# A fused attention, expert and gated layer kernel: gates sorted and tiles scaled in another order, constants made by GpSimd

## The chip, the core and the metric

The kernel runs on one core of a Trainium2 chip. The metric is the device time of one execution in microseconds (us), the median of several. The core has TensorE (PE in the rows; PEld is its loading of weights), VectorE (DVE), ScalarE (ACT), GpSimd (POOL) and SyncE (SP), which here only starts DMA transfers. Each engine works through its own list in order. They meet at semaphores: an instruction raises one when it is done, another engine waits until it has reached a number.

## What is computed

```python
# attention with decay, in blocks of 64 rows, for each head with its rate lam
intra = ((q @ k.T) * lam ** (i - j) for i >= j) @ v
inter = (q * lam ** (i + 1)) @ state
state = lam ** 64 * state + (k * lam ** (63 - i)).T @ v
x = (intra + inter)                      # 1536 tokens x 512

logits = x @ w_gate + modality_bias[modality_id]
e = argmax(logits); g = softmax(logits)[e]
x = g * (relu(x @ w1[e]) @ w2[e])        # 8 experts, 512 -> 1024 -> 512

h = x @ w_in                             # 512 -> 2048
out = (h * clip(h + 3, 0, 6) / 6) @ w_out
```

All arrays are float32. The two batches have 768 tokens each.

## The kernel before

Attention runs in 16 steps (`NH`), a step being one half of the tokens of one pair of heads of one batch. Step n needs a tile of queries and keys (`qk_in`) and one of keys and values (`kv_in`), four buffers each. TensorE multiplies queries with keys (`scores`, L992), makes the contribution to the state (`state_products`, L1004), the outputs (`outputs`, L1015), the gate's logits (`logits`, L1035) and a transpose to rows of tokens (`token_transposes`, L1089). The loop at L1104 puts scores and state products of step t beside the outputs of step t - 1 and the logits and transposes of step t - 2. VectorE masks the scores (`am`) and updates the states; ScalarE decays the keys (`kd`, L484), copies the outputs and stores rows to DRAM; GpSimd multiplies the queries by powers of lam (`qsT`, L388).

The start makes powers of lam. VectorE builds the mask of heads 0 and 1 by doubling (L657 to L669), from `anti`, an anti-diagonal of ones that comes with lam in one transfer. ScalarE builds rows of powers for the other heads' masks (`powers`, L541), which SP loads back as masks (L293) after `s_pw` has reached 15.

Batch 0 of the tokens is sorted by expert while batch 1 is still in attention. VectorE picks the expert (`expert_choice`), TensorE counts with triangles of ones (`prefix_sums`, L1054), VectorE turns counts into places (`positions`, `lanes`), and TensorE sorts the token numbers (`sort_ids`, L1071) and the gates (`sort_gates`, L1080) by multiplying with one-hot rows. GpSimd cuts the gates in three parts of bfloat16 (`gate_parts`, L406) and gathers the sorted rows from DRAM (`gather(t)`, L427), tile by tile of 128 tokens. VectorE scales each tile by its gates (`gated_rows(t)`, L778). TensorE transposes it (`sorted_transposes(t)`, L1096) into one of two PSUM banks; ScalarE copies it to `x_hi` (L511), VectorE subtracts (`sorted_lo(t)`, L873) to get the rest `x_lo`. Every float32 factor is split into such a pair, and each product is three matmuls.

Then come slots: 400 sorted tokens of one expert. A slot (L1177 on TensorE) has eight tiles j of the hidden width, each with a first product (12 matmuls) and, two tiles later, a second product (12). ScalarE makes `h_hi` and VectorE `h_lo` of each tile; after every second tile both split weights (`w_hi`, `w_lo`, two parts of 128 x 1024). Slots 0 and 1 are written out by hand, because the sorting of batch 1 runs in slot 0 and its tiles 6 to 11 are scaled and transposed in slot 1. `all_slots` (L816) makes the table from which all later slots take their expert and columns: 15 small operations on one partition. SP loads weights four pairs ahead; those of slot 2 and later need the table. `results_lo` (L865) splits the results of a slot. At last the dense layer runs over three groups of 512 tokens.

`keep_warm` (L982) issues matmuls of zeros. Three of them stand ahead of slot 0 (L1204).

Constants are loaded: `cst` (identity and gate weights, 128 KB), `half` (triangle, ones and lane numbers as bfloat16, 96 KB), `lam_c` (anti-diagonal and lam, 99 KB), `tbl` and `row`.

Of the kernel before, what the change touches and what calls it, by code (L numbers as in the profile page):

```python
# [29 lines left out]
def shape_constants(B, S, H, E, F_slot):  # L30

    T = B * S
    n_slots = B * (-(-S // F_slot) + E - 1)
    c = np.zeros((P, T_BIAS), np.float32)
    c[:, T_REV:T_REV + E] = E - np.arange(E)
    c[:, T_COUNT:T_COUNT + S // P] = 1 + np.arange(S // P)
    c[:, T_TILE:T_TILE + S // P] = P * np.arange(S // P)
    c[:, T_TOK:T_TOK + T // P] = P * np.arange(T // P)
    c[:, T_TOK + T // P:T_TOK + 2 * (T // P)] = np.arange(P)[:, None]
    half = np.zeros((P, 3 * P), np.float32)  # L40
    half[:, H_TRI:H_TRI + P] = np.triu(np.ones((P, P)), 1)
    half[:, H_ONE:H_ONE + P] = 1.0
    half[:, H_LANE:H_LANE + P] = np.arange(P) - P
    half = (half.view(np.uint32) >> 16).astype(np.uint16).view(np.int16)
    row = np.concatenate([np.tril(np.ones((E, E))).reshape(-1), np.repeat(np.arange(n_slots), E)])
    return {"tbl": c, "half": half, "row": row.astype(np.float32).reshape(1, -1)}


def build(nc, qk, kv, lam, w1, w2, w_in, w_out, cst_in, tbl_in, half_in, row_in, out):
    B, NPAIR, _, _, _, _ = qk.shape  # L50
# [25 lines left out]
    with ctx:  # L76
# [6 lines left out]

        cst = sb("cst", [P, cst_in.shape[1]])
        ident = cst[:, C_ID:C_ID + P]
        wg = cst[:, C_WG:C_WG + KC * 32].rearrange("p (c e) -> p c e", c=KC)
# [3 lines left out]
        half = sb("half", [P, 3 * P], mybir.dt.int16)  # L90
        tri_b = half[:, H_TRI:H_TRI + P].bitcast(BF16)
        one_b = half[:, H_ONE:H_ONE + P].bitcast(BF16)
        lane_b = half[:, H_LANE:H_LANE + P].bitcast(BF16)
        row = sb("row", [1, row_in.shape[1]])
# [64 lines left out]
        powers = sb("powers", [P, NPAIR, 2 * P], stack=early)  # L159
        lam_c = sb("lam_c", [P, DH + P + NPAIR + 2], stack=early)  # L160
        anti = lam_c[:, 0:DH + P]
        lam_row = lam_c[:, DH + P:DH + P + NPAIR]
        lam_sq = sb("lam_sq", [P, 7, 2], stack=early)
# [23 lines left out]
        s_row = sem("s_row")  # L187
        s_lam = sem("s_lam")
        s_pw = sem("s_pw")
        s_pz = sem("s_pz")  # L190
# [86 lines left out]
        def _(sp):  # L277
# [27 lines left out]
            load_mask(3)  # L305
            sp.dma_start(cst[:, :], cst_in).then_inc(s_cst, 16)
            load_qk(3)
# [64 lines left out]
        def _(pool):  # L372
            pool.memset(zeros[:, :], 0.0).then_inc(s_zero, 1)
            pool.memset(half6[:, :], 0.5).then_inc(s_ini, 1)
            pool.memset(powers[:, :, 0:P - 1], 0.0).then_inc(s_pz, 1)
            pool.memset(powers[:, :, P - 1:P], 1.0).then_inc(s_pz, 1)

            def decayed_queries(n):
                m = n % 2
                pool.wait_ge(s_qk[n % 4], 16 * (n // 4 + 1))  # L380
                if n >= 2:
                    pool.wait_ge(s_o, n - 1)
                if n in (0, 4):
# [50 lines left out]
            for n in range(NH):  # L434
                decayed_queries(n)
                if n in (4, 6):
                    padding(n // 2 - 2)
                if n == 12:
                    token_parts(0)
                if n == 13:  # L440
                    stored_rows(0)
                    gather(0)
                    sorted_gate_parts(0)
                    gather(1)
                    gather(2)
                if n == 14:
                    gather(3)
# [193 lines left out]
        def _(dve):  # L641
# [110 lines left out]
            def lanes(b):  # L752
                if b == 0:
                    dve.wait_ge(s_row, 32)
                for z in range(2):
                    tiles = slice(3 * z, 3 * z + 3)
                    dve.tensor_tensor(in_lane[:, tiles, :], lane_b.unsqueeze(1).to_broadcast([P, 3, P]),
                                      lane[:, tiles].unsqueeze(2).to_broadcast([P, 3, P]), ALU.is_equal)\
                       .then_inc(s_hot, 3)
# [113 lines left out]
            def sorted_lo(t):  # L873
# [105 lines left out]
        def _(pe):  # L979
# [55 lines left out]
            def logits(n):  # L1035
# [18 lines left out]
            def prefix_sums(b):  # L1054
                if b == 0:
                    pe.wait_ge(s_row, 32)
                pe.wait_ge(s_oh, 2 * b + 2)
                ohf = oh[:, :, :].rearrange("p t e -> p (t e)")
                pe.matmul(ps[:, BR, R_CNT:R_CNT + E], one_b, cnt[:, :], start=True, stop=True)
                pe.matmul(ps[:, BR, R_POS:R_POS + NTB * E], tri_b, ohf, start=True, stop=True)  # L1060
                for t in range(1, NTB):
                    pe.matmul(ps[:, BR, R_POS + t * E:R_POS + NTB * E], one_b, ohf[:, 0:(NTB - t) * E],
                              start=False, stop=True, skip_group_check=True)
                pp = ps[:, BR, R_POS:R_POS + NTB * E].rearrange("p (t e) -> p t e", e=E)
                for e in range(1, E):
                    ins = pe.matmul(pp[:, :, e:E], one_b,
                                    cnt[:, 0:E - e].unsqueeze(1).to_broadcast([P, NTB, E - e]),
                                    start=False, stop=True, skip_group_check=True)
                ins.then_inc(s_pre, 1)
# [19 lines left out]
            def token_transposes(n):  # L1089
                if n >= 1:  # L1090
                    pe.wait_ge(s_xo, n)
                for c in range(NCH):
                    ins = pe.transpose(ps[:, BX, c * P:(c + 1) * P], xT[:, n % 2, c * P:(c + 1) * P], ident)  # L1093
                ins.then_inc(s_xt, 1)

            def sorted_transposes(t):  # L1096
# [3 lines left out]
                for c in range(KC):  # L1100
                    ins = pe.transpose(ps[:, TB + t % 2, c * P:(c + 1) * P], rows[:, t % NTB, c * P:(c + 1) * P], ident)  # L1101
                ins.then_inc(s_st_t, 1)

            for t in range(NH + 2):  # L1104
                if t < NH:
# [97 lines left out]

            keep_warm(3, BO)  # L1204
            pe.wait_ge(s_xl, 4)
# [79 lines left out]
```

## Time and profile before

| | us |
|---|---|
| median of 3 executions (487.96 to 488.43) | 488.22 |
| the profiled execution | 488.99 |
| its span, first to last instruction | 487.2 |
| TensorE busy | 473.2 (97%) |
| VectorE busy | 251.1 (52%) |
| ScalarE busy | 204.9 (42%) |
| GpSimd busy | 51.7 (11%) |

The profile is one execution. TensorE is nearly always busy, so what counts is where it is not; the profile's table of 40 slices shows that all of it lies in the first quarter and at the end. There the rows of the timeline tell what the engine waited for, and the same stretch of the other engines what stood in front of that. DMA is busy for most of the first 85 us and moves 132 GB/s over the whole span.

### The profile page before, as it was taken

Reading aid. Unit: us, or ns where it says so; the run is one execution under the profiler, and the core shown is the slowest. Engines: PE = TensorE matmul, PEld = TensorE weight load, DVE = VectorE, ACT = ScalarE, POOL = GpSimd, SP = SyncE. Lnnn points to the kernel's source line nnn. Section 1 sums busy time; section 2 is a strip of 40 time slices with the busy share of each in tenths; the row PEclk is TensorE's granted clock in tenths of the full one; section 3 lists DMA queues with packets and bytes.
Section 4 is the critical chain, followed back from the end, with each engine's and each line's share of the span. In section 5 each row is a group of like instructions: output and inputs, shape, how many; then the busy total and the mean of one; then the engine's idle time right before and its main releaser. Section 6 shows DMA issues by size and latency. Waiting matters only on the chain.

```text
span 487.2 us, 7865 instructions
## 1 busy us (share of the span) xinstructions
PE 473.2 (97%) x2927; PEld 407.6 (84%) x2928; DVE 251.1 (52%) x442; ACT 204.9 (42%) x340; POOL 51.7 (11%) x66
## 2 busy tenths in 40 slices
PE   7999989999999999999999999999999999999994
PEld 4877779998999999998888888888888888888883
DVE  6459777768455344545444444544444545444441
ACT  7445464434444433434344444434434544333431
POOL 2543620060000000000000001100000030000003
PEclk9999999999999999999999999999999999999999
DMA  7999899266224243242222233432222243300002
GB/s 230 309 326 300 263 265 321 89 194 194 87 90 170 86 147 113 97 162 87 87 86 87 86 111 120 175 114 87 87 86 88 86 172 120 125 16 1 1 0 86
DMA packets 46405, 65.22 MB, mean 134 GB/s; under 512 B 2721, under 2 KB 30498, under 8 KB 46370
## 3 DMA queue, kind: packets, MB, share of 16 engines
q1 hardware_dynamic: 37906, 54.92, 33.8%
q0 software_dynamic: 1920, 6.29, 3.9%
q10 hardware_dynamic: 6544, 3.54, 2.4%
q8 instruction: 22, 0.36, 0.3%
q14 instruction: 13, 0.11, 0.1%
HBM read 58.06 MB, written 6.29 MB: 132 GB/s over the span
## 4 chain that ended last, share of the span: by engine, by line
PE 84%; DVE 3%; POOL 1%; issue 1%; ACT 1%; ACTq 0%; POOLq 0%; DVEq 0%
PE ps L1133 14%; PE ps L1165 14%; PE ps L1167 14%; PE ps L1135 14%; PE ps L1134 13%; PE ps L1166 13%; PE ps L1101 1%; DVE w_lo L862 0%; DVE x_lo L869 0%; PE ps L1093 0%; PE ps L1000 0%; PE ps L1031 0%; DVE x_lo L876 0%; POOL rows L430 0%; PE ps L1027 0%
## 5 line engine op out<-in xcount | busy, mean ns | idle before, releaser
L862 DVE TENSOR_TENSOR w_lo<-w_raw,w_hi 128x1024 fp32r<-128x1024 f32 x80 | 94.5, 1222 | 63.6 <-ACT w_hi L526 63.5
L1133 PE MATMUL ps<-x_hi,w_hi 128*128 128x512 f32 (+2 forms) x320 | 120.4, 376 | 0.0
L1135 PE MATMUL ps<-x_hi,w_lo 128*128 128x512 f32 (+2 forms) x320 | 119.2, 372 | 0.0
L1134 PE MATMUL ps<-x_lo,w_hi 128*128 128x512 f32 (+2 forms) x320 | 118.7, 371 | 0.0
L526 ACT ACTIVATE w_hi<-w_raw 128x1024 fp32r<-128x1024 f32 x80 | 80.5, 1052 | 51.4 <-PE ps L1167 50.9
L955 DVE SCALAR_TENSOR_TENSOR stage<-stage,ps 128x512 f32<-128x512 f32 x48 | 33.0, 687 | 101.2 <-ACT stage L619 100.2
L619 ACT ACTIVATE stage<-ps,half 128x512 f32<-128x512 f32 x48 | 33.1, 689 | 117.6 <-PE ps L1135 117.6
L1165 PE MATMUL ps<-w_hi,h_hi 128*128 128x512 f32 x192 | 75.9, 395 | 0.0
L1167 PE MATMUL ps<-w_hi,h_lo 128*128 128x512 f32 x192 | 75.4, 393 | 0.0
L1166 PE MATMUL ps<-w_lo,h_hi 128*128 128x512 f32 x192 | 74.7, 389 | 0.0
L1135 PEld LDWEIGHTS ps<-x_hi,w_lo 128*128 128x128 f32 x320 | 60.0, 188 | 8.3
L1134 PEld LDWEIGHTS ps<-x_lo,w_hi 128*128 128x128 f32 x320 | 60.1, 188 | 8.1
L1133 PEld LDWEIGHTS ps<-x_hi,w_hi 128*128 128x128 f32 x320 | 60.0, 188 | 8.1
L462 POOL DMA_INDIRECT out<-rows,out_ids x12 | 12.8, 1067 | 361.5 <-ACT rows L608 276.0
L1165 PE MATMUL ps<-h_hi,w_hi 128*128 128x400 f32 x128 | 43.8, 342 | 0.0
L1167 PE MATMUL ps<-h_hi,w_lo 128*128 128x400 f32 x128 | 43.8, 342 | 0.0
L1166 PE MATMUL ps<-h_lo,w_hi 128*128 128x400 f32 x128 | 43.7, 342 | 0.0
L1167 PEld LDWEIGHTS ps<-w_hi,h_lo 128*128 128x128 f32 x192 | 36.1, 188 | 8.7
L1166 PEld LDWEIGHTS ps<-w_lo,h_hi 128*128 128x128 f32 x192 | 36.1, 188 | 8.3
L1165 PEld LDWEIGHTS ps<-w_hi,h_hi 128*128 128x128 f32 x192 | 36.0, 188 | 7.6
L576 ACT ACTIVATE h_hi<-ps 128x400 fp32r<-128x400 f32 x32 | 16.1, 504 | 49.8 <-PE ps L1135 49.2
L948 DVE TENSOR_TENSOR h_lo<-stage,h_hi 128x512 fp32r<-128x512 f32 x48 | 32.9, 685 | 0.3
(141 smaller groups left out, 446.9 us busy)
## 6 DMA issues: line engine op xcount, KB each, us to landing
w_raw<-in_moe_w SPq DMA_DIRECT2D x32, 512.0 KB, 4.3
w_raw<-in_moe_w_in SPq DMA_DIRECT2D x24, 512.0 KB, 3.4
w_raw<-in_moe_w_out SPq DMA_DIRECT2D x24, 512.0 KB, 4.8
qk_in<-in_qk SPq DMA_DIRECT2D x16, 384.0 KB, 5.2
kv_in<-in_kv SPq DMA_DIRECT2D x15, 384.0 KB, 5.5
x_scratch<-stage ACTq DMA_DIRECT2D x16, 192.0 KB, 5.0
kv_in<-in_kv ACTq DMA_DIRECT2D x1, 384.0 KB, 3.9
mask<-powers SPq DMA_DIRECT2D x6, 64.0 KB, 5.0
```

The lines of the kernel that those rows point to most:

```text
L526: act.activation(w_hi[p % 2][:, part, :], w_raw[p % 4][:, part, :], ACTF.Copy).then_inc(s_whi, 1)
L576: act.activation(h_hi[:, j % 4, 0:SLOT], ps[:, HB + j % 2, 0:SLOT], ACTF.Relu)\
L619: act.activation(relu6[:, j % 2, :], ps[:, HB + j % 4, :], ACTF.Relu, bias=half6[:, :], scale=SCALE6).then_inc(s_r6, 1)
L862: dve.tensor_tensor(w_lo[p % 2][:, part, :], w_raw[p % 4][:, part, :], w_hi[p % 2][:, part, :].bitcast(F32), ALU.subtract).then_inc(s_wlo, 1)
L948: dve.tensor_tensor(h_lo[:, j % 4, :], gated[:, j % 2, :], h_hi[:, j % 4, :].bitcast(F32), ALU.subtract).then_inc(s_hlo, 1)
L955: dve.scalar_tensor_tensor(gated[:, j % 2, :], relu6[:, j % 2, :], 1.0, ps[:, HB + j % 4, :], ALU.min, ALU.mult).then_inc(s_gt, 1)
L1133: pe.matmul(bank_out, sh_, mh_, start=(z == 0), stop=False)
L1134: pe.matmul(bank_out, sh_, ml_, start=False, stop=False)
L1135: ins = pe.matmul(bank_out, sl_, mh_, start=False, stop=(z == len(pairs) - 1))
L1165: pe.matmul(o, a, mv, start=(j == 0), stop=False)
L1166: pe.matmul(o, a, mvl, start=False, stop=False)
L1167: ins = pe.matmul(o, al, mv, start=False, stop=(j == n_j - 1))
```

## The change

Five edits are made together.

1. `sort_gates(0)` on TensorE moves from the end of iteration 13 into iteration 14, behind `scores(14)`.
2. On VectorE, the scaling of tiles 2 and 3 is interleaved with `sorted_lo(0)` and `sorted_lo(1)`.
3. The three `keep_warm` matmuls ahead of slot 0 are removed.
4. In slot 0, the scaling of tiles 6 and 7 moves to the end of the slot, behind the sorted gates of batch 1; in slot 1 tiles 8 to 11 follow at tiles j = 0 to 3, and `all_slots` stands at j = 4.
5. Identity, anti-diagonal, triangle, ones and lane numbers are no longer loaded. GpSimd makes the anti-diagonal first of all but one memset, the others behind the queries of step 1. `lam` has 3 KB, `wg` 64 KB, and `half` has no transfer.

```diff
             pool.memset(zeros[:, :], 0.0).then_inc(s_zero, 1)
+            pool.memset(anti[:, :], 0.0).then_inc(s_anti, 1)
+            pool.wait_ge(s_anti, 1)
+            pool.affine_select(anti[:, :], anti[:, :], [[1, DH + P]], ALU.not_equal, 1.0, base=-(DH + P - 1),
+                               channel_multiplier=1).then_inc(s_anti, 1)
             pool.memset(half6[:, :], 0.5).then_inc(s_ini, 1)
...
+            def fixed_tables():
+                pool.memset(ident[:, :], 0.0).then_inc(s_id, 1)
+                pool.wait_ge(s_id, 1)
+                pool.affine_select(ident[:, :], ident[:, :], [[-1, P]], ALU.not_equal, 1.0, base=0,
+                                   channel_multiplier=1).then_inc(s_id, 1)
+                pool.memset(one_b[:, :], 1.0).then_inc(s_hb, 1)
+                pool.wait_ge(s_hb, 1)
+                pool.affine_select(tri_b[:, :], one_b[:, :], [[1, P]], ALU.is_gt, 0.0, base=0,
+                                   channel_multiplier=-1).then_inc(s_hb, 1)
+                pool.iota(lane_b[:, :], [[1, P]], base=-P, channel_multiplier=0, allow_small_or_imprecise_dtypes=True)\
+                    .then_inc(s_hb, 1)
...
                 decayed_queries(n)
+                if n == 1:
+                    fixed_tables()
...
             dve.wait_ge(s_pad, 1)
+            dve.wait_ge(s_anti, 2)
             dve.wait_ge(s_lam, 16)
...
+            gated_rows(2)
             sorted_lo(0)
+            gated_rows(3)
             sorted_lo(1)
-            gated_rows(2)
-            gated_rows(3)
...
-                    if index == 1 and j < NTB:
-                        gated_rows(NTB + j)
+                    if index == 1 and j < NTB - 2:
+                        gated_rows(NTB + 2 + j)
+                    if index == 1 and j == NTB - 2:
+                        all_slots()
...
                     if index == 0 and j == 7:
-                        all_slots()
                         sorted_gates(1)
+                        gated_rows(NTB)
+                        gated_rows(NTB + 1)
...
+                    if t == 14:
+                        sort_gates(0)
                     state_products(t)
...
-                if t == 13:
-                    sort_gates(0)
...
-            keep_warm(3, BO)
             pe.wait_ge(s_xl, 4)
             slot(0, SLOT, 0)
```

Line numbers of the changed program are higher by 10 to 15. TensorE at the end of iteration 13, before: L1044 are logits, L1093 the transposes, L1085 the sort of gates, L1000 the next scores, L1011 the state products.

```order
142 L1093 MATMUL ps<-cst,xT 128x128 x3
143 L1085 MATMUL ps<-gate_parts,in_lane 128x6 x18
144 L1000 MATMUL ps<-qk_in 128x128 x6
145 L1011 MATMUL ps<-kv_in,kd 64x64 x6
146 L1027 MATMUL ps<-qsT,st 64x128 x2
```

The same place after the change.

```order
142 L1108 MATMUL ps<-ident,xT 128x128 x3
143 L1014 MATMUL ps<-qk_in 128x128 x6
144 L1100 MATMUL ps<-gate_parts,in_lane 128x6 x18
145 L1025 MATMUL ps<-kv_in,kd 64x64 x6
146 L1041 MATMUL ps<-qsT,st 64x128 x2
```

The scores have moved ahead of the sort. VectorE from the end of slot 0 into slot 1, before: the last rows of `all_slots`, then the sorted gates (L775), `results_lo` (L869), and scaled tiles (L780) between the h_lo (L898).

```order
165 L832 COPY tabf<-s_incl_e 1x1
166 L833 COPY tabf<-s_incl_e 1x1
167 L834 CAST tab<-tabf 1x56
168 L775 COPY gate_sorted<-ps 128x6
169 L869 TENSOR_TENSOR x_lo<-ps,x_hi 128x400 x4
170 L780 TENSOR_SCALAR rows<-rows,gate_sorted 128x512
171 L898 SCALAR_TENSOR_TENSOR h_lo<-ps,h_hi 128x400
172 L780 TENSOR_SCALAR rows<-rows,gate_sorted 128x512
```

The same place after the change, from the split weights of slot 0's last tile (L873).

```order
154 L873 TENSOR_TENSOR w_lo<-w_raw,w_hi 128x1024 x2
155 L786 COPY gate_sorted<-ps 128x6
156 L791 TENSOR_SCALAR rows<-rows,gate_sorted 128x512 x2
157 L880 TENSOR_TENSOR x_lo<-ps,x_hi 128x400 x4
158 L791 TENSOR_SCALAR rows<-rows,gate_sorted 128x512
159 L911 SCALAR_TENSOR_TENSOR h_lo<-ps,h_hi 128x400
160 L791 TENSOR_SCALAR rows<-rows,gate_sorted 128x512
```

The table is gone from here and two scaled tiles have come ahead of `results_lo`. [...]

```order
6 L373 MEMSET zeros 128x512
7 L374 MEMSET half 128x1
8 L375 MEMSET powers 128x4x127
9 L376 MEMSET powers 128x4
10 L388 ISA
11 L388 TENSOR_TENSOR qsT<-qk_in,powers 128x384 x5
```

The same place after the change.

```order
6 L365 MEMSET zeros 128x512
7 L366 MEMSET anti 128x192
8 L368 ISA
9 L368 AFFINE_SELECT anti<-anti 128x192
10 L370 MEMSET half 128x1
11 L371 MEMSET powers 128x4x127
12 L372 MEMSET powers 128x4
13 L384 TENSOR_TENSOR qsT<-qk_in,powers 128x384 x2
```

[...]

## Rows read from the trace of the kernel before

**Rows 1.** Stretches: length, busy us (instructions) by engine, granted clock, DMA share, GB/s.
```profile
0.00:12.00 12.00, 8.96 (x76) 4.93 (x79) 8.38 (x30) 8.91 (x36) 3.21 (x10) 1.00 0.76 230
112.00:116.00 4.00, 2.81 (x17) 2.60 (x17) 4.00 (x8) 2.88 (x4) 0.00 (x0) 1.00 0.64 224
116.00:480.00 364.00, 364.00 (x1711) 315.00 (x1710) 168.52 (x213) 146.76 (x208) 10.51 (x10) 1.00 0.28 97
486.00:487.00 1.00, 0.00 (x0) 0.00 (x0) 0.00 (x0) 0.00 (x0) 0.00 (x0) 0.55 0.00 0
```

**Rows 2.** Timeline, start: start us, us, engine, line, operation, tiles [idle before <-releaser].
```profile
1.21 0.52 POOL L375 MEMSET powers<- 128x508 f32 x1
1.29 4.05 PE L986 MATMUL ps<-zeros 128*128 128x512 bf16 x10 [1.29 <-POOL zeros L373]
3.84 0.16 DVE L662 TENSOR_TENSOR lam_sq<-lam_c 128x2 f32<-128x2 f32 x1 [1.65 <-DMA lam_c<-in_lam]
7.42 0.61 DVE L668 SCALAR_TENSOR_TENSOR mask<-rows,lam_sq 128x128 f32<-128x128 f32 x2
8.13 1.49 ACT L484 ACTIVATE kd<-kv_in,mask 128x192 f32<-128x192 f32 x4
8.21 1.95 POOL L388 TENSOR_TENSOR qsT<-qk_in,powers 128x384 f32<-128x384 f32 x2 [6.44 <-DVE mask L668]
```

**Rows 3.** View of line 388 from 0 to 12 us: durations ns, first and last start.
```profile
L388 POOLq MODIFY_POOL_CONFIG  x2: 8/8/8, 1.7 to 1.7; - x2
```

**Rows 4.** DMA queues from 1.8 to 8.2 us: packets, MB, share.
```profile
q1 hardware_dynamic: 766, 1.84, 81.4%
q10 hardware_dynamic: 144, 0.39, 15.7%
```

**Rows 5.** Timeline of TensorE, state products of step 6.
```profile
27.90 0.57 PE L1011 MATMUL ps<-kv_in,kd 128*64 128x64 f32 x12 [1.20 <-ACT kd L484]
```

**Rows 6.** Timeline of TensorE, sort of gates and scores 14.
```profile
56.08 0.60 PE L1085 MATMUL ps<-gate_parts,in_lane 128*128 128x6 bf16 x18 [1.11 <-POOL gate_parts L419]
56.61 0.94 PE L1000 MATMUL ps<-qk_in 64*128 64x128 f32 x12
```

**Rows 7.** Timelines of VectorE and TensorE, end of attention.
```profile
65.03 1.29 DVE L876 TENSOR_TENSOR x_lo<-ps,x_hi 128x512 fp32r<-128x512 f32 x2 [1.40 <-ACT x_hi L513]
66.24 0.87 DVE L780 TENSOR_SCALAR rows<-rows,gate_sorted 128x512 f32<-128x512 f32 x2
...
66.77 1.09 PE L1101 MATMUL ps<-cst,rows 128*128 128x128 f32 x8 [1.07 <-DVE rows L780]
69.65 0.81 PE L986 MATMUL ps<-zeros 128*128 128x512 bf16 x3
```

**Rows 8.** View of line 346, SP's waits for the gathers: ns, starts.
```profile
L346 SPq EVENT_SEMAPHORE  x2: 17/22/27, 62.4 to 65.3; - x2
```

**Rows 9.** Gathers' landing; timelines of VectorE, ScalarE, GpSimd, SP in slots 0, 1.
```profile
DMA to landing us min/median/max: 3.3/4.0/5.6
...
106.35 0.29 DVE L819 TENSOR_TENSOR g<-row,s_excl_e 1x144 f32<-1x144 f32 x1
110.52 0.18 DVE L834 CAST tab<-tabf 1x56 int32<-1x56 f32 x1
127.64 0.57 DVE L898 SCALAR_TENSOR_TENSOR h_lo<-ps,h_hi 128x400 fp32r<-128x400 f32 x1
...
125.81 0.51 ACT L576 ACTIVATE h_hi<-ps 128x400 fp32r<-128x400 f32 x1
130.57 0.51 ACT L576 ACTIVATE h_hi<-ps 128x400 fp32r<-128x400 f32 x1 [1.56 <-PE ps L1135]
132.80 2.01 ACT L526 ACTIVATE w_hi<-w_raw 128x1024 fp32r<-128x1024 f32 x2 [1.72 <-PE ps L1167]
...
100.85 0.95 POOL L430 DMA_INDIRECT rows<-x_scratch,ids  x1 [0.30 <-issue]
...
112.23 0.37 SPq L338 DMA_DIRECT2D w_raw<-in_moe_w  x1
```

More of the change, by code:

```diff
@@ L39, in shape_constants, with build @@
     c[:, T_TOK + T // P:T_TOK + 2 * (T // P)] = np.arange(P)[:, None]
[L40 to L44, printed above, removed]
     row = np.concatenate([np.tril(np.ones((E, E))).reshape(-1), np.repeat(np.arange(n_slots), E)])
-    return {"tbl": c, "half": half, "row": row.astype(np.float32).reshape(1, -1)}
-def build(nc, qk, kv, lam, w1, w2, w_in, w_out, cst_in, tbl_in, half_in, row_in, out):
+    return {"tbl": c, "row": row.astype(np.float32).reshape(1, -1)}
+def build(nc, qk, kv, lam, w1, w2, w_in, w_out, wg_in, tbl_in, row_in, out):
     B, NPAIR, _, _, _, _ = qk.shape
@@ L81, in sem @@
             return ctx.enter_context(nc.semaphore(name))
-        cst = sb("cst", [P, cst_in.shape[1]])
-        ident = cst[:, C_ID:C_ID + P]
-        wg = cst[:, C_WG:C_WG + KC * 32].rearrange("p (c e) -> p c e", c=KC)
+        ident = sb("ident", [P, P])
+        wg = sb("wg", [P, KC, 32])
         tbl = sb("tbl", [P, tbl_in.shape[1]])
@@ L89, in build @@
         mod_raw = tbl[:, T_MOD:T_MOD + 2 * NT].bitcast(I32).rearrange("p (t w) -> p t w", w=2)
[L90 to L93, printed above, removed]
+        tri_b = sb("tri_b", [P, P], BF16)
+        one_b = sb("one_b", [P, P], BF16)
+        lane_b = sb("lane_b", [P, P], BF16)
         row = sb("row", [1, row_in.shape[1]])
@@ L159, in build @@
         powers = sb("powers", [P, NPAIR, 2 * P], stack=early)
-        lam_c = sb("lam_c", [P, DH + P + NPAIR + 2], stack=early)
-        anti = lam_c[:, 0:DH + P]
-        lam_row = lam_c[:, DH + P:DH + P + NPAIR]
+        lam_c = sb("lam_c", [P, NPAIR + 2], stack=early)
+        lam_row = lam_c[:, 0:NPAIR]
+        anti = sb("anti", [P, DH + P], stack=early)
         lam_sq = sb("lam_sq", [P, 7, 2], stack=early)
@@ L188, in build @@
         s_lam = sem("s_lam")
+        s_anti = sem("s_anti")
+        s_id = sem("s_id")
+        s_hb = sem("s_hb")
         s_pw = sem("s_pw")
@@ L305, in _ @@
             load_mask(3)
-            sp.dma_start(cst[:, :], cst_in).then_inc(s_cst, 16)
+            sp.dma_start(wg[:, :, :], wg_in).then_inc(s_cst, 16)
             load_qk(3)
@@ L753, in lanes @@
                 if b == 0:
[L754 removed]
+                    dve.wait_ge(s_row, 16)
+                    dve.wait_ge(s_hb, 3)
                 for z in range(2):
                     tiles = slice(3 * z, 3 * z + 3)
[L757 removed]
+                    dve.tensor_tensor(in_lane[:, tiles, :], lane_b[:, :].unsqueeze(1).to_broadcast([P, 3, P]),
                                       lane[:, tiles].unsqueeze(2).to_broadcast([P, 3, P]), ALU.is_equal)\
@@ L1055, in prefix_sums @@
                 if b == 0:
-                    pe.wait_ge(s_row, 32)
+                    pe.wait_ge(s_hb, 3)
                 pe.wait_ge(s_oh, 2 * b + 2)
                 ohf = oh[:, :, :].rearrange("p t e -> p (t e)")
-                pe.matmul(ps[:, BR, R_CNT:R_CNT + E], one_b, cnt[:, :], start=True, stop=True)
-                pe.matmul(ps[:, BR, R_POS:R_POS + NTB * E], tri_b, ohf, start=True, stop=True)
+                pe.matmul(ps[:, BR, R_CNT:R_CNT + E], one_b[:, :], cnt[:, :], start=True, stop=True)
+                pe.matmul(ps[:, BR, R_POS:R_POS + NTB * E], tri_b[:, :], ohf, start=True, stop=True)
                 for t in range(1, NTB):
-                    pe.matmul(ps[:, BR, R_POS + t * E:R_POS + NTB * E], one_b, ohf[:, 0:(NTB - t) * E],
+                    pe.matmul(ps[:, BR, R_POS + t * E:R_POS + NTB * E], one_b[:, :], ohf[:, 0:(NTB - t) * E],
                               start=False, stop=True, skip_group_check=True)
@@ L1065, in prefix_sums @@
                 for e in range(1, E):
-                    ins = pe.matmul(pp[:, :, e:E], one_b,
+                    ins = pe.matmul(pp[:, :, e:E], one_b[:, :],
                                     cnt[:, 0:E - e].unsqueeze(1).to_broadcast([P, NTB, E - e]),
@@ L1100, in sorted_transposes @@
                 for c in range(KC):
-                    ins = pe.transpose(ps[:, TB + t % 2, c * P:(c + 1) * P], rows[:, t % NTB, c * P:(c + 1) * P], ident)
+                    ins = pe.transpose(ps[:, TB + t % 2, c * P:(c + 1) * P], rows[:, t % NTB, c * P:(c + 1) * P], ident[:, :])
                 ins.then_inc(s_st_t, 1)
@@ L1265 @@
     lam = np.asarray(inputs["lam"])
-    lam = np.concatenate([np.zeros((P, DH), np.float32), np.eye(P, dtype=np.float32)[::-1],
-                          np.repeat(lam.reshape(H // 2, 2).T, DH, axis=0), np.tile(lam[:2], (P, 1))], axis=1)
+    lam = np.concatenate([np.repeat(lam.reshape(H // 2, 2).T, DH, axis=0), np.tile(lam[:2], (P, 1))], axis=1)
     arrays = {"qk": qk, "kv": kv, "lam": np.ascontiguousarray(lam)}
@@ L1272 @@
     gate[:, :, 0:E] = np.asarray(inputs["moe_w_gate"]).reshape(D // P, P, E).transpose(1, 0, 2)
-    arrays["cst"] = np.concatenate([np.eye(P, dtype=np.float32), gate.reshape(P, -1)], axis=1)
+    arrays["wg"] = gate
     arrays |= shape_constants(B, S, H, E, SLOT_COLUMNS)
```

10 lines of the change are left out of this document (3 added, 7 removed).

## The prediction

> **What bounds the kernel now.** I read the stretches first [rows 1]. From 116 to 480 us TensorE is busy in all of 364.00 us and moves only when its own work changes. It idles before that: 3.0 us in the first 12 and 1.19 us between 112 and 116; single rows add 1.20 us before 27.90 [rows 5], 1.11 before 56.08 [rows 6] and 1.07 before 66.77 [rows 7]. For each I then read who released it. So an edit pays only if it closes one of these gaps or takes work off TensorE ahead of 116 us, and a delay at the start is handed on. The profiled execution took 488.99 us (span 487.2, 1.8 outside), 0.77 above the median of 488.22. I sum on the span and subtract from the median.
>
> **The sort of gates.** At 56.08 TensorE has waited 1.11 us for GpSimd's last gate part [rows 6]. The 12 matmuls of the next scores stood behind it, though they need nothing of it. The row at 56.61 gives them 0.94, of which the last 0.07 overlaps the group behind: 0.87. Now they run in the hole: 54.97 + 0.87 = 55.84, the sort still starts at 56.08 since GpSimd's chain does not move. Gain 0.87.
>
> **The scaled tiles.** VectorE subtracts x_lo for tiles 0 and 1 from 65.03 for 1.29 us, then scales tiles 2 and 3 (0.87 us from 66.24), and TensorE's transposes start at 66.77 after 1.07 us of idleness [rows 7]. Now tile 2 is scaled in VectorE's idle time ahead of 65.03, and x_lo 0 can follow at once, 0.87 earlier than before, at 64.16 to 64.80. But tile 3 is scaled ahead of x_lo 1, and its gather is not moved by TensorE: the queue's wait for four gathers ended at 65.3 [rows 8]. So scaling 65.35 to 65.8, x_lo 1 to 66.45, and the transposes of tile 3, which wait for the PSUM bank that x_lo 1 frees, run 66.5 to 67.05, where they ended at 67.86. Both edits together give 0.81, not 0.87 + 1.07: the late gather takes the place of the wait. Queued behind that wait on VectorE are x_lo 1, the first w_lo and x_lo 2 and 3; by durations of the same rows they end at 69.0, when TensorE has finished its token transposes.
>
> **The three warming matmuls.** They stand at 69.65 for 0.81 us, some 0.16 of it under the end of the token transposes ahead: 0.65 of their own [rows 7]. With them gone slot 0 starts at 69.05 instead of 70.5. Gain 0.6 to 0.65, together 1.42. Their cover, a high clock, is not needed: TensorE stood for 1.19 us between 112 and 116 at a granted clock of 1.00, and is at 0.55 only past 486, some 5 us after its last matmul [rows 1].
>
> **The slot table.** all_slots occupies VectorE from 106.35 to 110.7 [rows 9], ahead of the scaling of tile 6, for which TensorE idles 1.19 us past 112 [rows 1]. Tiles 6 and 7 are now scaled right after the sorted gates, at 106.5. Gathers land 3.3 to 5.6 us after issue and that of tile 7 was issued at 100.85, so both are there or nearly so; they cost two scalings of 0.44 and block nothing. The gap of 1.19 goes, and results_lo, next on VectorE, no longer waits for the table. The table moves into slot 1, ahead of the h_lo of tile 4. That h_lo stood at 127.64 [rows 9], or 125.0 in the new time; after 4.35 us of table it ends at about 129.5. Who waits: TensorE's first product of tile 6. Tiles follow each other by 4.76 us (125.81, 130.57), each with two products of 2.16 us and 0.44 of transposes, so that product begins 2.6 us after the release at 130.5, or 130.5 in the new time. Cover 1.0 us; without it each microsecond more costs one. Also queued behind the table: the weights of slot 2. SP issued them 1.5 us after the table (112.23); now the table ends at 129.0 and SP issues at 130.5, landing about 134. ScalarE splits them at 133.8 before (the second of the pair at 132.80), 131.2 now, and would stand for some 3 us with h_hi of tile 6 behind it, at 136 instead of 133. TensorE reads that tile in its second product at 139.6 (three tiles' work further), so 3 us of cover. Gain 1.19, loss 0.
>
> **Constants made on the chip.** Removed: 64 KB of identity in cst, 96 KB of half, 96 of lam's 99 KB. Only the 64 KB lie ahead of the kv tile of step 6, for whose kd TensorE waits 1.20 us [rows 5]; at 230 GB/s, the mean of the first 12 us [rows 1], they are 0.3 us. lam comes first, in time that SP's later wait leaves free, and half later, where TensorE is full. Added on GpSimd behind step 1: two memsets, two selects and an iota of 128 columns, at 1.0 ns per column by the memset (0.52 for 508) and 2.6 by the two-input operation (0.98 for 384) [rows 2], so 0.6 to 1.7 us. GpSimd is busy in 3.21 of the first 12 us, none of it after step 1's operation ends at 10.16 [rows 1, 2], which hides them; without that cover they would delay step 2's queries by as much. First user is TensorE's logits of step 0, two steps on. Cost 0.
>
> Added ahead of VectorE's doubling: anti, a memset and a select of 192 columns, 0.2 + 0.2 to 0.5 us plus a semaphore, behind zeros; ready near 2.1 to 2.3. VectorE starts at 3.84 today, when lam lands [rows 2]. Also behind anti now: half6, which ScalarE awaits, and powers, which the masks' loads need with ScalarE's last power, near 7; both have over 1 us. lam of 3 KB may land sooner than the 99 KB; no row shows such a load, so between 0 and the 0.9 us in which the doubling would then meet anti and ScalarE's table load. I take 0.3, nearest to the row as it is, and 0.2 of the bytes, since an earlier chain eats some of them: 0.5.
>
> The unknown is GpSimd's code. Its two configuration rows stand at 1.7 us in line 388 [rows 3], ahead of the first two-input operation; in the changed program they stand ahead of the select of anti, on the path. What they start shows no duration. From below: nothing. From above: 6.4 us, as the next operation runs at 8.21. I take a value near nothing, for two reasons. That operation begins 0.18 us after the mask's last row ends at 8.03 (7.42 + 0.61), and ScalarE's kd, released by the same row, at 8.13: GpSimd is 0.08 behind it, as if it had only waited [rows 2]. And between 1.8 and 8.2 us all packets lie on the two rings of data, none on an instruction queue [rows 4]. Neither excludes 6 us, hence the first rival.
>
> [...]
>
> **Sum.** 1.42 + 1.19 + 0.5 = 3.1 us: 488.22 - 3.1 = **485.1**. Range of this case: start 0 to 0.9, tiles 0.6 to 1.1, so 484.3 to 486.2.
>
> **Rival 1, slower: the code load lands on the path.** With up to 6.4 us after 1.5, anti is ready at 8.3 and half6 behind it at 8.4; VectorE starts 4.5 us later than 3.84, and ScalarE's powers, which wait behind half6's consumer, 4.9 later, and kd at 8.13 [rows 2], which TensorE awaits, with them. The 1.20 us hole at 27 us closes, since SP's loads gain on the chain while it stands: 3.7 are left. TensorE would idle from about 8 to 13.9, and after the stop of about 481 to 486 its clock had fallen to 0.55 [rows 1]; matmuls would then take what the first ten did (4.05 us, 0.405 each [rows 2], against 0.27 of the three at 69.65 [rows 7], all 512 wide). If the low level lasts as long again, 1.4 us are lost, and none if it does not fall: 0 to 1.6 more. 3.7 to 5.3 against gains of 2.6: 489.3 to 490.9, taken as 490. It decides at a load of 5.3 us (1.5 until half6 would be missed, 1.2 of the hole, 2.6 of gains), and sooner if the clock falls. For it: the rows exist, and 6.4 us of room. Against: rows 4 and the reaction at 8.21. Chance 0.32.
>
> **Rival 2: a load of 2 to 4.5 us.** Same mechanism: 1.5 and 1.2 us of it are covered, the rest (up to 1.8) comes off the 2.6: 485.6 to 487.4. Chance 0.12.
>
> **Rival 3: the gains are given back at the table.** If the table or the weights behind it are over 1 us later than I count, TensorE stands before tile 6 of slot 1. 1 to 2 us back: 486.1 to 487.1. Chance 0.06.
>
> **Chances.** My case 0.50. Rival 1 0.32 (of it 0.05 within 0.2%), rival 2 0.12 (0.05 within), rival 3 0.06 (0.01 within). Of 0.2%, 0.98 us, is about what a measurement can tell from no change: faster 0.62, same 0.11, slower 0.27. The two main cases lie on both sides, so the range must reach into rival 1: 484.3 to 490.6.
>
> **What the profile would show.** Start of VectorE's doubling: 3.2 to 3.8 in my case, past 8 in rival 1, with GpSimd's select there. The scores ahead of the sort, the sort with at most 0.3 us of idleness before it. Transposes of tile 3 waiting for x_lo 1, and that for a gather. No idleness between 112 and 116; TensorE full in slot 1 past the table, SP's weights for slot 2 near 130. I am wrong if the first 12 us hold over 4 us of idleness, if the clock drops before 20 us, or if a hole stands in slot 1.

## The result and the profile after

| | before | changed |
|---|---|---|
| median of 6 executions, us | 488.33 | 483.78 |
| lowest and highest | 487.96, 489.69 | 483.40, 484.56 |
| the profiled execution | 488.99 | 484.05 |
| its span | 487.2 | 482.3 |

The ratio is 0.9901, with a 95% interval of 0.9885 to 0.9918: faster by 4.5 us where 3.1 were forecast, and 0.5 us below the low end of the range. The changed kernel was run twice more, beside later experiments, at 484.39 and 484.30 us. Over all 18 executions its median is 484.09, that of the 58 executions of the kernel before in all sets 488.49, 4.4 us apart. I use 484.09 as the reference where an experiment's own set held no run of the changed kernel. The changed kernel's own three medians lie 0.6 us apart, so differences of medians below that are weak evidence, and I read the traces beside them.

The same stretches as in [rows 1], the two in which slot 0 begins, and the one with the slot table: length, busy us and number of instructions by engine, granted clock, DMA share, GB/s, of the changed kernel.

```profile
0.00:12.00 12.00, 9.70 (x92) 5.76 (x93) 8.76 (x31) 9.50 (x38) 5.41 (x18) 1.00 0.77 254
64.00:68.00 4.00, 3.77 (x32) 2.97 (x31) 2.84 (x6) 2.41 (x5) 0.00 (x0) 1.00 0.98 236
68.00:72.00 4.00, 3.54 (x24) 3.24 (x22) 3.34 (x5) 3.18 (x6) 0.00 (x0) 1.00 1.03 364
112.00:116.00 4.00, 4.00 (x26) 3.96 (x25) 3.00 (x6) 0.64 (x2) 0.00 (x0) 1.00 0.00 0
116.00:144.00 28.00, 28.00 (x163) 27.84 (x162) 17.68 (x34) 12.48 (x20) 0.00 (x0) 1.00 0.55 185
```

The hole at 112 is gone, and TensorE stays full past the table, which now stands at 122. A new gap of 0.46 us stands between 68 and 72, where slot 0 now runs.

**The start** (timeline of the changed kernel; start, us, engine, line, operation, tiles, idleness ahead and its releaser), the answer to [rows 2 and 3].

```profile
1.25 0.26 POOL L366 MEMSET anti<- 128x192 f32 x1
1.74 0.34 POOL L368 TENSOR_SCALAR_AFFINE_SELECT anti<-anti 128x192 f32<-128x192 f32 x1 [0.24 <-POOL anti L366]
...
2.06 0.51 POOL L371 MEMSET powers<- 128x508 f32 x1
...
8.98 0.21 POOL L390 MEMSET ident<- 128x128 f32 x1
9.34 0.29 POOL L392 TENSOR_SCALAR_AFFINE_SELECT ident<-ident 128x128 f32<-128x128 f32 x1
9.58 0.21 POOL L394 MEMSET one_b<- 128x128 bf16 x1
9.86 0.29 POOL L396 TENSOR_SCALAR_AFFINE_SELECT tri_b<-one_b 128x128 bf16<-128x128 bf16 x1
10.11 0.24 POOL L398 IOTA lane_b<- 128x128 bf16 x1
11.44 1.00 POOL L384 TENSOR_TENSOR qsT<-qk_in,powers 128x384 f32<-128x384 f32 x1 [1.09 <-PE ps L1045]
```

```profile
2.71 0.16 DVE L673 TENSOR_TENSOR lam_sq<-lam_c 128x2 f32<-128x2 f32 x1 [0.45 <-DMA lam_c<-in_lam]
```

```profile
1.36 3.66 PE L1000 MATMUL ps<-zeros 128*128 128x512 bf16 x10 [1.36 <-POOL zeros L365]
5.23 0.94 PE L1014 MATMUL ps<-qk_in 64*128 64x128 f32 x12 [0.21 <-DMA qk_in<-in_qk]
...
7.85 0.57 PE L1025 MATMUL ps<-kv_in,kd 128*64 128x64 f32 x12 [0.28 <-ACT kd L494]
```

The last of these is the start of the state products of step 0. It was this, before:

```profile
8.98 0.57 PE L1011 MATMUL ps<-kv_in,kd 128*64 128x64 f32 x12 [0.94 <-ACT kd L484]
```

Line 368 has two configuration rows too, as line 388 had in [rows 3] (the view of line 368 from 0 to 3 us: durations ns, first and last start):

```profile
L368 POOLq MODIFY_POOL_CONFIG  x2: 11/11/11, 1.6 to 1.7; - x2
```

The select stands 0.24 us behind the memset that it waits for and runs for 0.34: the configuration rows ahead of it, with whatever they start, cost at most those 0.24 us. The five operations of the fixed tables take 1.24 us and end at 10.35, with GpSimd idle for 1.09 us behind them. VectorE's doubling starts 1.13 us sooner than the 3.84 of [rows 2], and the state products of step 0 at 7.85 instead of 8.98.

**The sort and the tiles**, the answer to [rows 6 and 7]: first TensorE, then VectorE.

```profile
52.73 0.94 PE L1014 MATMUL ps<-qk_in 64*128 64x128 f32 x12
53.80 0.60 PE L1100 MATMUL ps<-gate_parts,in_lane 128*128 128x6 bf16 x18
...
60.05 1.04 PE L1116 MATMUL ps<-ident,rows 128*128 128x128 f32 x8
62.65 0.63 PE L1116 MATMUL ps<-ident,rows 128*128 128x128 f32 x4
63.65 0.63 PE L1116 MATMUL ps<-ident,rows 128*128 128x128 f32 x4 [0.36 <-DVE x_lo L887]
```

```profile
60.72 0.55 DVE L791 TENSOR_SCALAR rows<-rows,gate_sorted 128x512 f32<-128x512 f32 x1
61.81 0.69 DVE L887 TENSOR_TENSOR x_lo<-ps,x_hi 128x512 fp32r<-128x512 f32 x1 [0.54 <-ACT x_hi L523]
62.42 0.48 DVE L791 TENSOR_SCALAR rows<-rows,gate_sorted 128x512 f32<-128x512 f32 x1
62.82 0.68 DVE L887 TENSOR_TENSOR x_lo<-ps,x_hi 128x512 fp32r<-128x512 f32 x1
```

The scores run ahead of the sort, which has no idleness of 0.15 us or more before it. The transposes of tile 3 wait for x_lo 1, as forecast, but in this execution its tile was there in time, and their end, at 64.28, comes 10.48 us after the start of the sort, where it took 11.78. Before, the transposes of tiles 0 and 1 stood here:

```profile
63.20 1.04 PE L1101 MATMUL ps<-cst,rows 128*128 128x128 f32 x8
```

**The new wait in slot 0**: TensorE, ScalarE and VectorE there.

```profile
71.94 0.42 PE L1148 MATMUL ps<-x_hi,w_hi 128*128 128x400 f32 x1 [0.47 <-DVE h_lo L911]
```

```profile
67.26 1.06 ACT L536 ACTIVATE w_hi<-w_raw 128x1024 fp32r<-128x1024 f32 x1 [0.50 <-ACT stage L508]
68.99 1.06 ACT L536 ACTIVATE w_hi<-w_raw 128x1024 fp32r<-128x1024 f32 x1 [0.67 <-DMA w_raw<-in_moe_w]
```

```profile
67.71 0.49 DVE L791 TENSOR_SCALAR rows<-rows,gate_sorted 128x512 f32<-128x512 f32 x1 [1.16 <-DMA rows<-x_scratch,ids]
...
70.08 1.23 DVE L873 TENSOR_TENSOR w_lo<-w_raw,w_hi 128x1024 fp32r<-128x1024 f32 x1 [0.51 <-ACT w_hi L536]
71.22 0.57 DVE L911 SCALAR_TENSOR_TENSOR h_lo<-ps,h_hi 128x400 fp32r<-128x400 f32 x1
```

Slot 0 begins 4.1 us sooner, and the second pair of weights, issued behind the gathers, lands too late for it: w_hi at 68.99, w_lo behind it at 70.08, h_lo behind that.

**The table** in slot 1, the answer to [rows 9].

```profile
122.16 0.29 DVE L830 TENSOR_TENSOR g<-row,s_excl_e 1x144 f32<-1x144 f32 x1
...
126.33 0.18 DVE L845 CAST tab<-tabf 1x56 int32<-1x56 f32 x1
126.43 0.56 DVE L911 SCALAR_TENSOR_TENSOR h_lo<-ps,h_hi 128x400 fp32r<-128x400 f32 x1
```

```profile
132.21 1.06 ACT L536 ACTIVATE w_hi<-w_raw 128x1024 fp32r<-128x1024 f32 x1 [3.43 <-DMA w_raw<-in_moe_w]
```

ScalarE stands for 3.43 us for the weights of slot 2 (some 3 were forecast), and TensorE never stops: the covers held.

### The profile page after: what moved, and what is told of

It reads as the page before. It is cut to its first block, busy times and chain, and to the rows that moved or that the text cites. A ratio compares the mean times of both kernels' runs of the same rounds, so it can differ in the third digit from the quotient of the medians.

```text
span 482.3 us, 7869 instructions
## 1 busy us (share of the span) xinstructions
PE 472.4 (98%) x2924; PEld 407.1 (84%) x2925; DVE 251.5 (52%) x442; ACT 204.6 (42%) x340; POOL 53.3 (11%) x73
## 4 chain that ended last, share of the span: by engine, by line
PE 91%; DMA 4%; ACT 1%; POOL 1%; issue 1%; DVE 1%; SPq 0%; ACTq 0%; POOLq 0%
PE ps L1180 14%; PE ps L1182 14%; PE ps L1181 14%; PE ps L1148 14%; PE ps L1150 14%; PE ps L1149 14%; PE ps L1014 2%; DMA w_raw<-in_moe_w 1%; PE ps L1045 1%; PE ps L1041 1%; PE ps L1108 1%; DMA rows<-x_scratch,ids 1%; DMA x_scratch<-stage 1%; PE ps L1025 1%; DMA mask<-powers 1%
## 5 line engine op out<-in xcount | busy, mean ns | idle before, releaser
L873 DVE TENSOR_TENSOR w_lo<-w_raw,w_hi 128x1024 fp32r<-128x1024 f32 x80 | 94.7, 1222 | 63.8 <-ACT w_hi L536 63.7
```

Of the source, the lines that this page charges most:

```text
L873: dve.tensor_tensor(w_lo[p % 2][:, part, :], w_raw[p % 4][:, part, :], w_hi[p % 2][:, part, :].bitcast(F32), ALU.subtract).then_inc(s_wlo, 1)
```

## Experiments

The first reading of the two traces (in us) was: 1.13 at the start, 1.20 by the hole of [rows 5], which is closed, 0.86 by the sort, 0.45 by the tiles, 0.65 by the warming, 1.19 by the table, and 0.46 given back. Its second term was the boldest, and it fell.

### The constants: alone, undone, and in halves

Alone (the kernel before with edit 5 only):

> The kernel before with the constants made on the chip and nothing else changed. Theory: this part is worth 2.3 us, 1.1 at the start (VectorE's doubling starts at 2.7 instead of 3.84 us, because the first load has 3 KB instead of 99) and 1.2 by the closed hole ahead of the state products of step 6: 486.0. Rival (the prediction's size): 0.5 us, 487.8. Second rival: part of the gain needs the new order of the work behind it, so that alone it gives under 2: above 486.4.

Undone:

```diff
-            sp.dma_start(wg[:, :, :], wg_in).then_inc(s_cst, 16)
+            sp.dma_start(cst[:, :], cst_in).then_inc(s_cst, 16)
...
+            sp.dma_start(half[:, :], half_in).then_inc(s_row, 16)
...
-        lam_c = sb("lam_c", [P, NPAIR + 2], stack=early)
+        lam_c = sb("lam_c", [P, DH + P + NPAIR + 2], stack=early)
```

> The changed kernel with all constants loaded as before; sort of gates, scaled tiles, warming matmuls and slot table stay as changed. Theory: 2.3 us slower than the changed kernel, 486.1, doubling at 3.8, and the hole of 1.2 us at step 6 is back. Rival (the prediction's size): 0.5 slower, 484.3; then the orders would be worth 4.

Only the first two of these hunks, so that the anti-diagonal alone is made:

> The changed kernel with the anti-diagonal made by GpSimd and lam of 3 KB, but identity, triangle, ones and lane numbers loaded as before. Both theories: doubling at 2.7. Theory A (the 64 KB of identity and 96 KB of half with their issue time on SP's queue made the hole at step 6): the hole is back and larger, as TensorE comes 1.1 earlier to a kv tile that lands as late as before, 485.5 to 486.1. Theory B (the hole closed because SP's queue, which waits for the powers, starts 1.1 earlier and lam's 96 KB are gone): under 0.4 of idleness at step 6, 483.8 to 484.2.

Only the last hunk, so that the anti-diagonal alone is loaded:

> The changed kernel with the anti-diagonal loaded with lam again (99 KB), the other tables made by GpSimd. Both theories: doubling back at 3.8. Theory A (identity and half made the hole at step 6): no hole, only the start is lost, 484.9. Theory B (SP's earlier start closed it): the start and most of the hole are lost, 485.7 to 486.1.

| | median, us | against 484.09 | state products 0 start | waits for kd, steps 3 to 7 |
|---|---|---|---|---|
| constants alone, old orders | 487.36 (12 executions) | (1.1 under the kernel before) | 8.69 | none |
| all loaded | 485.56 | +1.5 | 8.87 | none |
| tables loaded, anti made | 483.90 | -0.2 | 8.40 | none |
| anti loaded, tables made | 485.38 | +1.3 | 8.79 | 0.34, 1.08 |

The part is worth 1.1 us alone (487.36 against 488.49) and 1.5 in the changed kernel, under the 2.3 of the first reading and over the 0.5 of the forecast. The 160 KB of identity and half and GpSimd's work in their place show no worth (0.2 us is within the scatter): theory A fell. All of it is lam and the anti-diagonal. And the hole of [rows 5] doesn't belong to the loads as such: in the profile with all constants loaded it is missing.

### Bytes or operation

```diff
-        lam_c = sb("lam_c", [P, NPAIR + 2], stack=early)
-        lam_row = lam_c[:, 0:NPAIR]
+        lam_c = sb("lam_c", [P, DH + P + NPAIR + 2], stack=early)
+        lam_row = lam_c[:, DH + P:DH + P + NPAIR]
         anti = sb("anti", [P, DH + P], stack=early)
```

> The changed kernel in which the first load, lam, is padded back to 99 KB, while GpSimd still makes the anti-diagonal and all other tables: the bytes alone are put back. Theory: the gain of the constants is the size of lam's load, so VectorE's doubling starts at 3.8 again and the time is that of the run with the anti-diagonal loaded: 485.2 to 485.6. Rival (what was worth 1.6 us was that all is made by GpSimd, whatever lam's size, or the load's descriptors rather than bytes): doubling near 2.7 and 483.8.

485.30 us, ratio 0.9939 (0.992 to 0.9957): 1.2 slower than the reference, and the doubling is back:

```profile
3.95 0.16 DVE L673 TENSOR_TENSOR lam_sq<-lam_c 128x2 f32<-128x2 f32 x1 [1.69 <-DMA lam_c<-in_lam]
```

So the size of the first load carries the gain of the constants; GpSimd made the anti-diagonal and the tables here too.

### Each order put back

The sort (`sort_gates(0)` back at the end of iteration 13):

> The changed kernel with the sort of gates back ahead of the scores of the next step. Theory (as predicted): TensorE stands for about 1.1 us ahead of the sort and the 0.87 us are lost: 484.65. Rival: a gather or x_lo is late behind it anyway and hides it, so that under 0.4 is lost: below 484.2.

484.96 us, +0.9 (its six executions lie between 484.03 and 486.80), with the old hole in its place:

```profile
54.95 0.61 PE L1100 MATMUL ps<-gate_parts,in_lane 128*128 128x6 bf16 x18 [1.12 <-POOL gate_parts L427]
62.07 1.04 PE L1116 MATMUL ps<-ident,rows 128*128 128x128 f32 x8
...
65.67 0.63 PE L1116 MATMUL ps<-ident,rows 128*128 128x128 f32 x4 [0.37 <-DVE x_lo L887]
```

The tiles:

```diff
-            gated_rows(2)
             sorted_lo(0)
-            gated_rows(3)
             sorted_lo(1)
+            gated_rows(2)
+            gated_rows(3)
```

> The changed kernel with VectorE's old order: x_lo of tiles 0 and 1, then tiles 2 and 3 scaled. The prediction: the gather of tile 3 is what comes last, so that this reorder is worth nothing beyond what the sort brings (0.81 for both, where the sort alone is 0.87): 483.8. Theory now, from the rows of four executions with the new order (1.04 to 1.30 us shorter between the sort and the end of the transposes of tile 3 in three of them, 0.70 in one): the transposes stand behind VectorE for 1.07 us again and 0.2 to 0.5 are lost: 484.0 to 484.3.

484.25 us, +0.2, which the medians can't tell from nothing.

```profile
53.78 0.60 PE L1100 MATMUL ps<-gate_parts,in_lane 128*128 128x6 bf16 x18
60.03 1.10 PE L1116 MATMUL ps<-ident,rows 128*128 128x128 f32 x8
63.60 1.09 PE L1116 MATMUL ps<-ident,rows 128*128 128x128 f32 x8 [0.76 <-DVE rows L791]
```

The traces part the two edits. From the start of the sort to the first transposes of sorted tiles it is 7.12 us in the three profiles with the old place of the sort and 6.25 in all fourteen with the new one: 0.87, as forecast to the digit. From there to the end of the transposes of tile 3 it is 4.66 in the three profiles with VectorE's old order and 4.22 to 5.43 in the fourteen with the new one, 4.50 on average: 0.43 less at best and 0.16 on average (the old order was not seen with a gather over 0.30 late, so that the average may be too low). The best three (the first profile of the changed kernel is one) are those in which VectorE waits for none of the four gathers. In the others it waits 0.24 to 1.21 us for that of tile 1, and in three also for that of tile 3, for 0.17 to 0.51. Over both stretches it is 11.78 us with both edits undone, 10.91 with the sort's alone, and 10.77 on average with both (thirteen profiles, 10.47 to 11.68).

The slot table (`all_slots` back ahead of `sorted_gates(1)`, tiles 6 and 7 scaled in slot 1):

> The changed kernel with the slot table back in slot 0, ahead of the scaling of tile 6. Theory (as predicted): the hole of 1.19 us between 112 and 116 is back (some 4 us earlier) and nothing else changes: 485.0. Rival: the table in slot 1 costs something there that goes away with it, so that under 0.9 is lost: below 484.7.

485.78 us, +1.7, more than the hole. The window with the hole, then TensorE's rows at tiles 6 and 7:

```profile
106.00:112.00 6.00, 4.82 (x28) 4.37 (x27) 5.76 (x17) 3.56 (x6) 0.00 (x0) 1.00 0.51 152
```

```profile
109.95 0.66 PE L1113 MATMUL ps<-ident,rows 128*128 128x128 f32 x4 [1.18 <-DVE rows L791]
114.94 0.60 PE L1113 MATMUL ps<-ident,rows 128*128 128x128 f32 x4
```

These two are 4.99 us apart, with the new order 4.77 (108.40 and 113.17). So a second piece of 0.22, which no row shows as idleness, goes with the hole: 1.4 in all.

The warming (`keep_warm(3, BO)` back), with the changed kernel again on the same chip:

> The changed kernel with the three warming matmuls back ahead of slot 0. Theory: they occupy TensorE for 0.54 us of their own (from the end of the transposes of tile 3 to the first product of slot 0 it was 2.25 us with them and 1.71 without, in six executions), and the first products gain nothing from them, so 484.3. Rival: the products of slot 0 wait for h_lo or w_lo 0.5 us later anyway, and the warming is hidden by that: 483.8.

> The changed kernel as it is, once more, on the chip of the other three, so that differences of 0.3 us can be read. Both theories: 483.6 to 484.0. Its second profile tells which gaps of the first were chance: I expect the start of the state products between 7.85 and 8.7, no hole at step 6, none at 112 to 116, and the wait of 0.47 in slot 0 gone in more cases than not.

485.09 against 484.39: +0.7. From the end of the transposes of tile 3 to slot 0's first product it is 2.25 us with the three matmuls (three profiles) and 1.71 without, 0.54 less. The granted clock is 1.00 in both. The second profile of the changed kernel:

```profile
1.36 4.45 PE L1000 MATMUL ps<-zeros 128*128 128x512 bf16 x10 [1.36 <-POOL zeros L365]
5.74 1.65 PE L1014 MATMUL ps<-qk_in 64*128 64x128 f32 x12
7.33 1.47 PE L1000 MATMUL ps<-zeros 128*128 128x512 bf16 x6
8.72 0.57 PE L1025 MATMUL ps<-kv_in,kd 128*64 128x64 f32 x12
```

```profile
2.62 0.16 DVE L673 TENSOR_TENSOR lam_sq<-lam_c 128x2 f32<-128x2 f32 x1 [0.36 <-DMA lam_c<-in_lam]
```

The doubling is early again, but TensorE is busy without a pause to 8.72 and doesn't wait for kd at all: its own first matmuls (4.45 us for the ten, not 3.66, and then 1.65 for the twelve scores, not 0.94) are what comes last. The median of this set, 484.39, lies above the 483.6 to 484.0 that were expected. Slot 0 has no wait here.

### Is the hole at step 6 a matter of bytes?

```diff
             load_mask(7)
+            for z in range(2):
+                sp.dma_start(ballast[:, z, :], w_in[z * P:(z + 1) * P, 0:384]).then_inc(s_bal, 16)
             load_kv(6)
```

> The changed kernel with 384 KB that nobody reads, loaded on SP's queue right ahead of the kv tile of step 6, where the 64 KB of identity were some transfers ahead before. Theory (the transfers bind there, and 1 KB costs about 3.1 ns at the 325 GB/s of 20 to 24 us): the kv tile lands 1.2 us later, TensorE stands at step 6 for 0.6 to 1.2 us more than in the same execution without, 484.8 to 485.4; so 64 KB are worth 0.2. Rival A (the queue has slack of over 1.2 us there): no change, 484.0. Rival B (few bytes decide a whole hole, as the first pair of traces read): over 2 us, above 486.

485.62 us against 484.30 of the changed kernel in the same set, +1.3, and TensorE waits there:

```profile
26.98 0.57 PE L1029 MATMUL ps<-kv_in,kd 128*64 128x64 f32 x12 [0.96 <-ACT kd L498]
```

That is a little more than the 484.8 to 485.4 of the theory. 384 KB cost 1.3 us, so 64 KB are worth 0.2 by proportion, an estimate: bytes count there, but the identity's cannot have closed a hole of 1.20.

### Two edits for a faster version

> The changed kernel with two edits against the wait of 0.47 us in slot 0 that stood in its profile: SP issues the second pair of weights of slot 0 when three of the four gathers have landed, not all four, and VectorE takes the second half of w_lo of the first pair ahead of the scaling of tile 5. Theory: the weights land about 1.5 us sooner, no wait in slot 0, 483.3 to 483.6. Rival: that wait stood only in some executions (it is in one of five with this start of slot 0), and the earlier weights take bandwidth from the gather of tile 3, which comes last ahead of slot 0: 483.8 to 484.5.

> The changed kernel with three instead of six warming matmuls behind the first scores. Theory: since the doubling starts at 2.7, kd is ready at 7.85, but TensorE is held by its own queue until 8.1 to 8.7 in the executions whose first ten matmuls take 4.45 us; with 0.74 us of that gone it starts at 7.9 in all of them: 483.2 to 483.5. Rival: TensorE then waits for kv tiles at steps 5 to 7 by as much, and nothing is gained: 483.8. Second rival: the idle time lowers its clock: above 484.5, with a granted clock below 1.00 before 20 us.

> The changed kernel again, as the one the other two are read against: 483.7 to 484.5. Theory: whether the hole at step 6 stands differs from execution to execution, and the time with it.

> The changed kernel with both mending edits: second pair of weights after three gathers, w_lo ahead of the scaling of tile 5, and three instead of six warming matmuls behind the first scores. Alone each was 0.36 us below the changed kernel on the same chip. Theory: they sit at different places and add up: 0.5 to 0.8 below the changed kernel of this set. Rival: each gain was chance or the two meet the same gathers, under 0.3 below.

```diff
-                for r in range(4):
+                for r in range(3):
                     sp.wait_ge(s_srt[r], 16)
...
-            gated_rows(5)
             w_lo_part(0, 0, 1)
+            gated_rows(5)
...
-                        keep_warm(6)
+                        keep_warm(3)
```

The first two hunks alone: 484.03; the last alone: 484.04; both against 484.39, where some 483.2 to 483.6 were expected. Together 484.69 against 484.30 (six executions of 483.46 to 485.82), so the two differences of 0.36 were scatter. The first edit is not seen to act: slot 0's wait is 0.20 us with it, and 0.47, none and 0.73 in the three profiles of the changed kernel. The shorter warming does: the state products start at 7.84 although the ten matmuls took 4.45. But that profile has a wait of 0.70 for kd at step 6. No version is shown to be faster than the changed kernel.

## Why the prediction was wrong, and where it was right

The forecast's terms, the profile of before less the mean of the three profiles of the changed kernel, and what undoing the part costs by medians:

| us | forecast | three profiles | undone |
|---|---|---|---|
| start | 0.5 (with bytes) | 0.82 | 1.2 to 1.5 (with next) |
| waits for kd, steps 3 to 7 | 0 | 1.05 | |
| sort and tiles | 0.81 | 1.14 | 0.9 and 0.2 |
| warming | 0.6 | 0.54 | 0.7 |
| table | 1.19 | 1.32 | 1.7 |
| new wait in slot 0 | 0 | -0.47 | |
| sum | 3.1 | 4.4 | 4.7 to 5.0 |

The spans differ by 4.5 (487.2 against a mean of 482.7), the medians by 4.4; the parts undone one by one add up to more, each with the scatter of its median. The new wait in slot 0 is counted as the time by which the slot up to the transposes of tile 6 is longer than in the profile without it (0.57, 0 and 0.84, of which the rows list 0.47 and 0.73). The 1.32 is the time from slot 0's first product to the last matmul, without that wait: 410.53 before, 409.21 on average after.

**The step that failed is the sum's term "0.3, nearest to the row as it is, and 0.2 of the bytes": the constants were put at 0.5 us and are worth 1.1 to 1.5.** An earlier first load was named as the mechanism; its size was put too small, in two places. First, its upper bound. The doubling starts at 2.57 to 2.96 in the profiles with the small load and at 3.65 to 3.95 in the four with 99 KB, some 1.1 us sooner. I had let it meet the anti-diagonal and ScalarE's table load (1.28 us from 1.24 in the profile of before) after 0.9, had expected it at 3.2 to 3.8, and for want of a row took 0.3, a value at the low end; the anti-diagonal was ready at 2.08. Second, I treated what is late next as one number. Of the 1.1 us TensorE takes 0.64 on average (state products 0 at 7.81 to 8.72, mean 8.29, in the ten profiles with the small load, all six warming matmuls and no ballast, against 8.79 to 9.08, mean 8.93, in the four with 99 KB), as its own first matmuls then come last in most of them. SP, which waits for the same powers, issues the first masks 1.07 sooner, and the seven groups of loads behind them, up to 14 us, 0.95 to 1.34 sooner, so the kv tiles gain on TensorE. Before, then changed:

```profile
7.00 1.21 SPq L293 DMA_DIRECT2D mask<-powers  x2
```

```profile
5.93 1.21 SPq L286 DMA_DIRECT2D mask<-powers  x2
```

Waits for kd at steps 3 to 7 average 0.77 us in the four profiles with 99 KB (1.20, 0, 1.42, 0.44) and 0.24 in the ten without (0.44, 1.31, 0.62, seven times none). 0.64 + 0.53 is 1.2, the price of the padding. That the lead of SP's queue does the second half is argued from these counts, which overlap, and is not tested alone.

**Sort of gates**: right, 0.87 by the traces and 0.9 by the median. **Scaled tiles**: the two edits together gave 1.01 on average in thirteen profiles (11.78 less 10.77) for 0.81, so the size was near, and the runs fit a late gather that eats most of the reorder. But it is mostly the gather of tile 1, which the forecast did not have, and seldom that of tile 3. The forecast's time for the latter came from one profile, in which SP's wait for the four gathers ended 9.2 us behind the start of the sort ([rows 8], 65.3); in the other profiles with that wait it is 8.4 to 9.0, and 9.8 once. Nor does the reorder give back the whole wait of 1.07 when no gather is late: it gives 0.43, as the transposes of tile 3 then wait for x_lo 1. **Warming**: 0.54 for 0.6, and the granted clock stayed at 1.00. **Slot table**: the hole and both covers as described, some 0.2 us more behind it. The table ended at 126.51, where the forecast had 129.0, and SP issued the weights of slot 2 at 128.05 instead of 130.5, so the covers were larger than worked out. **Fixed tables**: no cost shows in the run that loads them. **Missed altogether**: the wait in slot 0, from 4 us of earlier start against weights whose issue hangs on the gathers; it stood in two of three profiles. The bounds that the forecast names for its own case give 485.8 as the upper end, not 486.2.

**Rivals.** 1 and 2, a code load on GpSimd of 2 to 6.4 us, fell at one row: the select at 1.74 with 0.24 us ahead of it and the next memset behind it at 2.03. From the memset's end to the select's end no more than 0.6 us pass, and from 1.4 to 8.0 us of that profile no packet lies on an instruction queue: no run shows a load of code behind the configuration rows. The two reasons against it in the forecast ([rows 2, 4]) had pointed there, and 0.44 was much for a mechanism that no row showed. 3, gains given back at the table, did not happen.

## What to carry to other kernels

The first transfer of a chain should hold only what its first reader needs: cutting it from 99 to 3 KB was worth 1.2 us here, and making the other tables on the chip nothing that shows (483.90 us with them loaded, against 484.09). When a start moves, follow every queue that waits for the same event, since the transfers behind it get a lead even where the compute engine hardly does: in the second profile of the changed kernel SP's masks went out at 5.93 instead of 7.00, and the state products of step 0 started at 8.72 instead of 8.98. And one trace against one trace does not price a wait for a transfer: look for the hole in other executions before it becomes a term (at step 6 it was 0.62, 1.31 or none with the same program up to there).

## What the runs showed of the hardware

- The 3 KB load landed 1.7 to 2.0 us after its issue (thirteen profiles), the 99 KB one 2.8 to 3.0 (four).
- The first ten matmuls (128 x 512, bfloat16) took 3.66 to 4.45 us from one execution to the next, with a granted clock of 1.00 in the rows; the twelve scores behind them took 0.94 to 1.65, the next six always 1.47. With the small load the two together moved the start of the state products by up to 0.9 us.
- On GpSimd a select over 128 x 192 float32 took 0.34 us, over 128 columns 0.29, an iota of 128 bfloat16 columns 0.24. The idle time ahead of the first select, in which its line's two configuration rows of 11 ns stand, was 0.24 to 0.25 us in the fourteen profiles in which GpSimd makes the anti-diagonal.
- The wait for kd at step 6 is 0.62 and 1.31 us in two profiles and absent in seven, all of programs that are the same as the changed kernel up to there; the five to twelve times of each run lie 0.9 to 2.8 us apart, and 19 of the kernel before 5.5 (487.60 to 493.06).
